# Attention stage of a three-layer kernel: RMS gain on VectorE, double-buffered inputs, first layer norm on ScalarE, last transform by token group

## The diff under test

The multiplication by g_norm moves from GpSimd (four instructions of 96x256 for a group) to VectorE (two of 96x512, inside `normalise`). k, v and q get two sets of buffers, and a batch's loads are issued when the products of the batch two before it are done. The weight-block sums stand at other places (`SUMMED`), and their split comes at the end of a step. ScalarE copies the mirrored row. ScalarE also makes the layer norm of the first supertile, in the last two steps, with its sums taken by the activation's accumulator. The last batch's transform over tokens is accumulated token group by token group in four banks of PSUM, as the groups are folded, with the turns of the first supertile between them.

```diff
-    k_sb = at("k_sb", o, [128, 5, D])
-    v_sb = at("v_sb", o + 10240, [128, 5, D])
-    q_sb = at("q_sb", o + 20480, [128, NP, 2 * NT * PT])
     kv_sb = at("kv_sb", o + 29696, [128, NP, 128])
-    o = base + 31744
-    k0_sb = at("k0_sb", o, [128, 5, D])
-    v0_sb = at("v0_sb", o + 10240, [128, 5, D])
-    q0_sb = at("q0_sb", o + 20480, [128, NP, 2 * NT * PT])
+
+    sets = (base + 31744, base)
+    k_sb = [at(f"k_sb{r}", sets[r], [128, 5, D]) for r in range(2)]
+    v_sb = [at(f"v_sb{r}", sets[r] + 10240, [128, 5, D]) for r in range(2)]
+    q_sb = [at(f"q_sb{r}", sets[r] + 20480, [128, NP, 2 * NT * PT]) for r in range(2)]
...
-        sin_ps = [banks[7], banks[3], banks[7]]
-        first_tr_ps = [banks[1], banks[2], banks[4]]
+
+
+        last_seq_ps = [banks[5], banks[6], banks[0], banks[3]]
+        first_tr_ps = [banks[1], banks[2]]
+
+        def sin_ps(b, t):
+            if b == B - 2 and t == 2:
+                return banks[4]
+            return banks[3] if t == 1 else banks[7]
...
-        SUM_MIDDLE, SUM_END = {1: 0, 2: 2, 3: 4, 4: 5, 5: 6, 6: 7}, {1: 1, 2: 3}
-        SPLIT_EARLY, SPLIT_END = {2: 1, 3: 3}, {1: 0, 2: 2, 3: 4, 4: 5, 5: 6, 6: 7}
-        MOVED = {2: (0, 1), 3: (2, 3), 4: (4,), 5: (5,), 6: (6,), 7: (7,)}
+        SUMMED = {1: (0,), 2: (1, 2), 3: (3, 4), 4: (5, 6), 5: (7,)}
...
             def load_kv(b):
-                sp.dma_start(k_sb[:, 0:4, :], k_main[b]).then_inc(kv_loaded, 16)
-                sp.dma_start(k_sb[0:64, 4, :], k_rest[b]).then_inc(kv_loaded, 16)
-                sp.dma_start(v_sb[:, 0:4, :], v_main[b]).then_inc(kv_loaded, 16)
-                sp.dma_start(v_sb[0:64, 4, :], v_rest[b]).then_inc(kv_loaded, 16)
+                r = b % 2
+                if b >= 2:
+                    sp.wait_ge(kv_summed, b - 1)
+                sp.dma_start(k_sb[r][:, 0:4, :], k_main[b]).then_inc(kv_loaded[r], 16)
+                sp.dma_start(k_sb[r][0:64, 4, :], k_rest[b]).then_inc(kv_loaded[r], 16)
+                sp.dma_start(v_sb[r][:, 0:4, :], v_main[b]).then_inc(kv_loaded[r], 16)
+                sp.dma_start(v_sb[r][0:64, 4, :], v_rest[b]).then_inc(kv_loaded[r], 16)
 
             def load_q(b):
-                sp.dma_start(q_sb[:, :, :], q_t[b]).then_inc(q_loaded, 16)
+                if b >= 2:
+                    sp.wait_ge(att_done, 2 * NT * (b - 1))
+                sp.dma_start(q_sb[b % 2][:, :, :], q_t[b]).then_inc(q_loaded[b % 2], 16)
...
             load_unit(UNITS[0])
-
-            def next_q(b):
-                sp.wait_ge(att_done, 2 * NT * b)
-                load_q(b)
-
-            def next_kv(b):
-                sp.wait_ge(kv_summed, b)
-                load_kv(b)
+            load_unit(UNITS[1])
...
-            next_kv(2)
-            load_unit(UNITS[1])
+            load_kv(2)
+            load_q(2)
             for b in range(2, B):
-                next_q(b)
                 if b < B - 1:
-                    next_kv(b + 1)
-                for n in MOVED[b]:
+                    load_kv(b + 1)
+                    load_q(b + 1)
+                for n in SUMMED.get(b - 1, ()):
                     store_unit(UNITS[n])
+                store_u(b - 2)
+                for n in SUMMED.get(b - 1, ()):
                     if n + 2 < 8:
                         load_unit(UNITS[n + 2])
                 if b == 6:
-                    for q in range(NCH):
+                    for q in range(4):
                         load_in(q)
-                store_u(b - 2)
+
+            sp.wait_ge(att_done, 2 * NT * (B - 1))
+            for q in (4, 5):
+                load_in(q)
             store_u(B - 2)
...
+            def last_seq_part(s, t):
+
+                ps, dt = last_seq_ps[s], s % 2
+                if s < 2:
+                    rows = PT + 1 if t == 0 else PT
+                    last = nc.tensor.matmul(ps[:, 0:KC], ce_sb[0:rows, t, 128 * dt:128 * (dt + 1)],
+                                            cseq_sb[0:rows, t, :], start=(t == 0), stop=(t == NT - 1))
+                else:
+                    cols = 128 - dt
+                    last = nc.tensor.matmul(ps[0:cols, 0:KC], so_sb[:, t, 128 * dt:128 * dt + cols],
+                                            sseq_sb[:, t, :], start=(t == 0), stop=(t == NT - 1))
+                if t == NT - 1:
+                    last.then_inc(seq_done, 1)
...
-            seq_transform(B - 1, False)
+            def first_turn(q):
+                if q >= 2:
+                    pe.wait_ge(a_ready, q - 1)
+                turn_in(q, first_tr_ps[q % 2])
+
...
+            pe.wait_ge(folded, NT * (B - 1) + 1)
+            pe.wait_ge(seq_copied, 8 * (B - 1))
+            pe.wait_ge(kv_copied, 2 * B)
+            for s in range(3):
+                last_seq_part(s, 0)
             pe.wait_ge(scaled, 6 * B)
-            for q in range(NCH):
-                if q >= 3:
-                    pe.wait_ge(a_ready, q - 2)
-                turn_in(q, first_tr_ps[q % 3])
+            for q in range(4):
+                first_turn(q)
+            pe.wait_ge(folded, NT * (B - 1) + 2)
+            for s in range(3):
+                last_seq_part(s, 1)
+            for q in range(4, NCH):
+                first_turn(q)
+            pe.wait_ge(folded, NT * B)
+            for s in range(3):
+                last_seq_part(s, 2)
+            pe.wait_ge(ds_ready, NT * (B - 2) + 2)
+            for t in range(NT):
+                last_seq_part(3, t)
+            pe.wait_ge(seq_copied, 8 * (B - 1) + 1)
+            seq_column()
             feature_transform(B - 1, False, more=False)
...
                 for s in slots:
                     rows = 127 if s == 3 else 128
                     act.wait_ge(seq_done, 8 * b + s + 1)
-                    nc.scalar.activation(pt_sb[0:rows, s, :], seq_ps[s % 2][0:rows, 0:KC], ACT.Copy).then_inc(seq_copied, 1)
+                    ps = last_seq_ps[s] if b == B - 1 else seq_ps[s % 2]
+                    nc.scalar.activation(pt_sb[0:rows, s, :], ps[0:rows, 0:KC], ACT.Copy).then_inc(seq_copied, 1)
...
+            def copy_row(b):
+
+                act.wait_ge(x_ready, 2 * NT * b + 2)
+                if b >= 2:
+                    act.wait_ge(row_fixed, b - 1)
+                nc.scalar.activation(mrow_sb[:, b % 2, :], x_sb[b % 3][0:1, 1, :], ACT.Copy).then_inc(mrow_ready, 1)
+
+
+            def ln_total(q):
+                if q in (4, 5):
+                    act.wait_ge(more_loaded[q - 4], 16)
+                    act.wait_ge(ln_squared, q - 1)
+                else:
+                    act.wait_ge(in_loaded[q], 16)
+                    if q >= 2:
+                        act.wait_ge(ln_summed, q - 1)
+                nc.scalar.activation(ln_junk[q % 2][:, :], in_buffer(q)[:, :], ACT.Copy,
+                                     accum_out=ln_sum[:, q:q + 1]).then_inc(ln_summed, 1)
+
+            def ln_centre(part, n):
+                act.wait_ge(ln_summed, part.stop)
+                nc.scalar.activation(ln_mean[:, part], ln_sum[:, part], ACT.Copy, scale=-1.0 / D).then_inc(ln_centred, 1)
+
+            def ln_square(q):
+                act.wait_ge(ln_centred, 1 if q < 4 else 2)
+                if 2 <= q < 4:
+                    act.wait_ge(ln_squared, q - 1)
+                nc.scalar.activation(ln_junk[q % 2][:, :], in_buffer(q)[:, :], ACT.Square, bias=ln_mean[:, q:q + 1],
+                                     accum_out=ln_sq[:, q:q + 1]).then_inc(ln_squared, 1)
+
+            def ln_root():
+                act.wait_ge(ln_squared, NCH)
+                nc.scalar.activation(ln_sd[:, :], ln_sq[:, :], ACT.Sqrt, bias=ln_eps[:, :],
+                                     scale=1.0 / D).then_inc(ln_rooted, 1)
+
+            def ln_apply(q):
+                act.wait_ge(ln_shifted, 1)
+                u = in_buffer(q)
+                nc.scalar.activation(u[:, :], u[:, :], ACT.Identity, bias=ln_shift[:, q:q + 1],
+                                     scale=ln_ri[:, q:q + 1]).then_inc(in_ready, 1)
+
             def phase1_step(b, first, more):
                 square(b, 0, False)
                 square(b, 1, False)
-                root(b, 0)
-                if b in SPLIT_EARLY:
-                    split_unit_hi(UNITS[SPLIT_EARLY[b]])
-                copy_seq(b - 1, (0, 1))
+                if not more:
+                    ln_centre(slice(0, 4), 0)
+                    for q in range(4):
+                        ln_square(q)
+                if b - 1 in SUMMED:
+
+                    copy_seq(b - 1, (0, 1))
+                    root(b, 0)
+                else:
+                    copy_seq(b - 1, (0,))
+                    root(b, 0)
+                    copy_seq(b - 1, (1,))
                 root(b, 1)
-                copy_seq(b - 1, (2, 3))
+                copy_seq(b - 1, (2,))
+                if not more:
+                    ln_total(4)
+                copy_seq(b - 1, (3,))
+                if not more:
+                    ln_total(5)
                 copy_g(b - 1)
```

(154 more changed lines are left out.)

6 lines of the change are left out of this document (3 added, 3 removed).

## The program it belongs to

```python
# attention without softmax, then RMS norm over each head
kv = einsum('bhsd,bhse->bhde', k, v)
out = einsum('bhsd,bhde->bhse', q, kv)
x = out / sqrt(mean(out * out, axis=-1) + 1e-06) * g_norm      # -> [8, 576, 512]
# first layer
u = x + real(fft(fft(x, axis=1), axis=2))
un = (u - mean(u)) / sqrt(var(u) + 1e-06)                      # over the 512 features
y = u + maximum(un @ w_ch1, 0) @ w_ch2                         # 512 -> 2048 -> 512
# second layer
z = y + (y.T @ U @ V).T                                        # mixes the 576 tokens, rank 32
result = z + maximum(z @ w2_ch1, 0) @ w2_ch2
```

## Baseline

| | before |
|---|---|
| median of 3 runs | 1804.05 us (1793.33 to 1805.09) |
| profiled execution, its own time | 1797.89 us |
| its span | 1796.1 us |
| TensorE busy | 1727.2 us (96%) |
| VectorE busy | 1374.7 us (77%) |
| ScalarE busy | 787.5 us (44%) |
| GpSimd busy | 368.7 us (21%) |
| mean granted TensorE clock | 0.982 |

### One profiled run, no edit

One profiled execution on the slowest core, in us unless ns is written; L12 is line 12 of the kernel. 1 busy time (PEld: TensorE's weight loads), 2 busy tenths in 40 slices (PEclk: granted clock), 3 DMA queues, 4 the chain that ended last, 5 costly groups with the idle time before them and its releaser, 6 DMA issues.

```text
span 1796.1 us, 27550 instructions
## 1 busy us (share of the span) xinstructions
PE 1727.2 (96%) x10772; PEld 1662.7 (93%) x10772; DVE 1374.7 (77%) x1679; ACT 787.5 (44%) x1126; POOL 368.7 (21%) x308
## 2 busy tenths in 40 slices
PE   6889979989999999999999999999999999999999
PEld 5667759979999999999999999999999999999999
DVE  5779986998797788887876866966956857758567
ACT  2333434644554554545444445434434434443343
POOL 2879974331010010010010021020100100100200
PEclk9889989999999999999999999999999999999999
DMA  8477658998899798898987777866866867767663
GB/s 259 163 242 248 216 177 292 355 347 317 292 323 333 276 347 307 294 347 287 325 293 244 253 249 261 326 228 232 278 225 235 276 216 248 268 221 256 230 243 127
DMA packets 124977, 478.53 MB, mean 266 GB/s; under 512 B 12401, under 2 KB 49777, under 8 KB 84146
## 3 DMA queue, kind: packets, MB, share of 16 engines
q1 hardware_dynamic: 123634, 475.60, 75.3%
q10 hardware_dynamic: 1216, 1.18, 0.2%
HBM read 398.09 MB, written 78.64 MB: 265 GB/s over the span
## 4 chain that ended last, share of the span: by engine, by line
PE 74%; DVE 15%; issue 5%; POOL 3%; DMA 2%; SPq 2%; ACT 1%; DVEq 0%; POOLq 0%
PE pair L873 11%; PE pair L875 11%; PE pair L874 11%; PE pair L904 6%; PE pair L906 6%; PE pair L905 6%; PE pair L893 5%; PE pair L896 5%; PE pair L895 5%; DVE t_lo L1410 3%; PE pair L676 2%; DVE t_raw L1429 2%; PE tr_ps L769 1%; DVE w_sb L1342 1%; SPq L469 1%
## 5 line engine op out<-in xcount | busy, mean ns | idle before, releaser
L873 PE MATMUL pair<-t_hi,w_sb 128*128 128x384 f32 x1344 | 460.1, 342 | 4.8 <-DVE h_sb L1447 4.3
L874 PE MATMUL pair<-t_lo,w_sb 128*128 128x384 f32 x1344 | 455.5, 339 | 0.0
L875 PE MATMUL pair<-t_hi,w_sb 128*128 128x384 f32 x1344 | 455.3, 339 | 0.0
L1647 POOL TENSOR_TENSOR t_raw<-a_sb 128x768 f32<-128x768 f32 x60 | 129.4, 2158 | 1197.2 <-PE pair L896 475.1
L1120 ACT ACTIVATE t_hi<-t_raw 128x768 fp32r<-128x768 f32 x240 | 203.1, 847 | 289.7 <-DVE t_raw L1429 289.5
L1410 DVE TENSOR_TENSOR t_lo<-t_raw,t_hi 128x768 fp32r<-128x768 f32 x300 | 308.3, 1032 | 13.5 <-ACT t_hi L1108 12.2
L893 PE MATMUL pair<-w_sb,t_hi 128*128 128x256 f32 x1008 | 286.3, 284 | 8.2 <-DVE t_lo L1410 7.5
L895 PE MATMUL pair<-w_sb,t_hi 128*128 128x256 f32 x1008 | 283.7, 281 | 0.0
L896 PE MATMUL pair<-w_sb,t_lo 128*128 128x256 f32 x1008 | 283.7, 281 | 0.0
L873 PEld LDWEIGHTS pair<-t_hi,w_sb 128*128 128x128 f32 x1344 | 252.7, 188 | 12.8 <-issue 7.5
L874 PEld LDWEIGHTS pair<-t_lo,w_sb 128*128 128x128 f32 x1344 | 252.8, 188 | 3.0
(11 more groups left out here) (158 smaller groups left out, 2375.5 us busy)
## 6 DMA issues: line engine op xcount, KB each, us to landing
w_sb<-wc SPq DMA_DIRECT2D x268, 1024.0 KB, 5.5
wc<-w_sb SPq DMA_DIRECT2D x20, 1024.0 KB, 5.3
w_raw<-wr1a SPq DMA_DIRECT2D x24, 512.0 KB, 6.7
w_raw<-wr1b SPq DMA_DIRECT2D x24, 512.0 KB, 4.2
wc<-pb SPq DMA_DIRECT2D x16, 640.0 KB, 4.8
w_raw<-wr2a SPq DMA_DIRECT2D x10, 1024.0 KB, 7.0
wc<-pb_v SPq DMA_DIRECT2D x16, 640.0 KB, 7.6
q_sb<-q_t SPq DMA_DIRECT2D x8, 1152.0 KB, 8.9
```

Of the source, the lines that this page charges most:

```text
L873: nc.tensor.matmul(ps, w_hi, hi[:, x, :], start=(fresh and x == 0), stop=False, skip_group_check=True)
L874: nc.tensor.matmul(ps, w_hi, lo[:, x, :], start=False, stop=False, skip_group_check=True)
L875: last = nc.tensor.matmul(ps, w_lo, hi[:, x, :], start=False, stop=(x == 1), skip_group_check=True)
```

## On the chip

New time over old: 0.990, so faster.

The changed kernel took 1781.55 us (median, 1777.94 to 1781.72), the kernel before 1801.91 us (median of 4 runs): ratio 0.990, 95% interval 0.9874 to 0.9926. It is about 1% faster. The profiled execution took 1781.72 us.

What follows compares the result with a forecast made beforehand. VectorE was taken to set the pace from about 140 us to the attention stage's end, TensorE close behind; earlier steps were longer than their work. Terms 11 - 2 + 8 gave about 17 us less: 1787 us, range 1774 to 1801 us.

Steps and rivals of the forecast that it cites:

- The early steps: Attention stage before about 140 us: later split and earlier k, v, q loads bring two steps to about 29 us, gaining 10 to 12.
- the long one: Step between sine-part (seq) transform starts at 76.83 and 115.49 us, 38.7 us long, forecast to fall to about 29 us.
- The steady steps: Attention stage from about 140 us: each stays within 1 us of its former length, 0 to 4 us lost in all.
- VectorE's balance: Steady steps: g_norm multiplications add about 4.5 us a step; faster folds, less the row copy, take back 3 to 4 us.
- The tail: End of the attention stage: layer norm on ScalarE and the last transform started by groups bring 7 to 9 us.

## Afterwards

### Why the prediction was right, and where its terms were not

Main cause. The kernel is about 18 to 20 us (ratio 0.990) faster because two waits ahead of the token transform went together: ScalarE's split of a weight unit no longer stands ahead of its copies for TensorE, and g_norm no longer stands in GpSimd's queue. Neither half does it alone. With g_norm on VectorE as the only change the kernel took 1795.45 us, ratio 0.9982. With all of the change but g_norm, which stayed on GpSimd with the weight sums between its groups, it took 1793.52 us, ratio 0.9972. Together they take 1781.55 us. The traces show why, from 60 to 240 us. With the old order TensorE keeps waiting for the copies behind the split (18.6 us, 18.3 before). With the new order but GpSimd's g_norm it waits for folds that wait for g_norm (22.5 us). In the changed kernel it waits 7.8 us for the copies and 3.9 us for the folds.

How much comes only with both is less sure. By the ratios the halves are worth 3 and 5 us and some 10 us come only with both, give or take about 6 us, an estimate from the three intervals. But in the profiled execution of the kernel with all but g_norm, the first token transform started 6.4 us late, behind a late load of batch 0's v that the edit does not touch. From the first token transform to the first load of a raw weight block, one profile each gives 8.5 us for g_norm alone, 2.6 us for the rest alone and 14.2 us for the whole change, so that 3.1 us come only with both. The rest of the change is itself several things: the order of the splits, the second input buffers, the places of the weight sums, and the tail. Which of the first three carries it was not separated.

The early steps: predicted 10 to 12 us gained, measured 19.6 us. One step fell from 38.6 to 27.9 us, as forecast (38.7 to about 29). The first did not move (24.2 to 24.0 us between starts of the token transform). The next one, taken as 28.6 us and sound, was 35.8 us by the starts of the cosine part, and fell to 26.9 us. It held the same wait of 7.6 us. The prediction counted from the start of the sine part, which comes right behind the wait. By those marks the steps are 32.0, 38.7 and 28.6 us, and the two waits lie in the first two: the 32.0 us passed for nearly normal and hid a wait. They fell to 24.1, 27.8 and 28.8 us, 18.5 us in all; the prediction had put the step ahead of the long one at 29 us. So the size of this term failed by the choice of the mark. Its cause was named rightly, the split ahead of the copies, as far as it goes. Moved alone, the split did end these waits, but TensorE then waited 27.3 us for q and the kernel took 1817.94 us. By the order of SyncE's queue it is the earlier load of q, into the second set of buffers, that makes the move possible; before, TensorE's wait for q was only 0.9 us. This was not run by itself. Part of the 19.6 us is also work moved: the next two steps lose 8.4 us to it.

The steady steps: predicted 0 to 4 us lost, by VectorE's balance alone. The balance came out much as forecast. A product costs 764 ns (forecast 650 to 900), 34.8 us in all. The folds give back 22.5 us, worked out over 24 folds from five instructions whose means fell by 319, 119, 156, 228 and 115 ns. But VectorE did not set the pace alone, as the prediction had it from 140 us on: from 120 to 240 us it was busy for 107.41 us before and TensorE for 110.38. With g_norm moved alone the four steady steps became 1.0 to 2.8 us shorter, 6.8 us in all, though VectorE was then busy for 114.52 of the 120 us. Its waits for GpSimd's g_norm, 6.2 us from 60 to 240 us before, were gone. With the rest of the change in place, g_norm on GpSimd instead of VectorE cost 12 us (1793.52 us for 1781.55), of which the late start may be a part. So the sign of this term was wrong: the move was booked as a loss and was a gain. What the changed kernel loses in its middle, 8.4 us in two steps, is the second weight unit that each now holds; with the units spread they took 27.9 and 26.1 us and other steps grew by 2.5 and 8.4 us, with 1782.59 us in all.

The tail: predicted 7 to 9 us, measured 1.0 us from batch 6's token transform to the main part's second half, and 2.4 us to the end of the span. The first product of the main part comes 19.5 us earlier, 5.7 us more than the stage had gained until then. The first load of a raw weight block comes only 14.0 us earlier, and the first product of the main part's second half 14.8 us. With the last transform held back until all groups were folded, the first product came 3.75 us later and the time was 1781.67 us, the same. In the changed kernel the additions of batch 6's transform start at 233.68 us, after 20.4 us in which GpSimd waited for VectorE, since its unfolding now stands behind the last folds; its stores run until 242.1 us and the weight loads follow in the same queue. The term failed at the step from "TensorE is ready sooner" to "the main part runs sooner". The layer norm on ScalarE was not run by itself; VectorE's busy time from 240 to 260 us fell from 18.95 to 11.19 us, in a window that now holds later work, and how much of the span is due to it stays open.

So 1787 us for 1781.55 us came about by terms that erred against each other: 11 us for 19.6 early, 2 us lost for 5.8 lost between the token transforms of batches 3 and 6, 8 us for 2.4 in the tail. The range and the direction held, in part by luck; the ledger did not.

Why the folds became faster: their adds read both inputs from SBUF and slow down beside GpSimd. In the changed kernel they take 0.68 us at 228.5 and 229.1 us, with GpSimd idle, and 1.21 us at 206.3 us beside it. The multiplication in normalise, which reads one input from PSUM, took 682 ns in both kernels. The Trainium skill (page "SBUF — State Buffer", section "SBUF: two separate sides") says that VectorE and GpSimd share one pair of ports, held for a whole instruction by whichever starts first, and that a VectorE instruction with two SBUF inputs takes part in this against a GpSimd one that reads SBUF; these rows are in line with it. The Trainium skill (page "Perfetto Trace Analysis", section "Optimizing Scalar/DVE Operations") warns that moving work between the two might not help, as they share a port. Here it did help, since what moved stood in the chain from normalise to fold, but alone by only 0.2% of the time.

### What to carry to other kernels

When a step repeats, take its length between several marks, one ahead of and one behind each wait, before calling a step sound. An engine's queue passes waits on: a split that waits for a sum, a q load behind a store, a fold behind another engine's product. Undoing one of them can show the next, so such changes may be worth less singly than together, and one of them alone can lose: the split moved by itself cost 19 us. Before counting time saved at the end of a stage, find what starts the next one; here it was a load that stood behind the stage's last stores, and products that came 3.75 us earlier bought nothing.

### What the runs showed of the hardware

A copy of 96x2 elements on VectorE took 0.16 us while GpSimd was idle (220.8 us in the changed kernel) and 0.68 us beside it (208.2 us); its size hardly matters against its neighbour. After its first wait of 7.6 us in the kernel before, TensorE's granted clock was 0.50 from 76 to 83 us, the lower of its two levels, 1.2 GHz, and the six products behind the wait took 3.26 us in place of 1.73 us at 2.4 GHz, so each such wait cost more than its length. In both profiled executions with g_norm on GpSimd and the new order, TensorE waited over 4 us more for batch 0's v, and the first token transform started at 48.4 and 48.5 us in place of 42.0 us. With the sums between the groups, the second small part of v was issued at 3.03 us and landed 14.2 us later; in the changed kernel it was issued at 2.76 us and TensorE did not wait for it. The kernels have the same loads there; what delayed it, and whether it happens in their other runs, is open. So they are compared from that mark on where their stages are compared: 213.5 us up to the first raw weight load with the sums between the groups, 216.1 us before, 201.9 us after the change.
